# Layer two of a three-part kernel, regrouped into three sets of 512 tokens, with the clips taken from PSUM

## The edit

All 12 units of layer two are wide: three groups of four blocks, four units each. The four blocks of the first group are transposed in step 3 of layer one's last group, straight from the kept output; that output is now kept in rows of 384 with its last 64 features twice, so the gathering copies are gone and the keeping has one more ScalarE operation for each block. The masked third part of a block's rounding goes to a buffer of its own, and the low part is made by two subtractions. The clip is now the first operation behind the way in: it reads the PSUM bank and writes SBUF with a cap of 20 on the value instead of a cap on the exponential, and the exponential runs in place on SBUF. A unit's four clips come ahead of its four copies to SBUF, where a clip and a copy alternated; clips no longer wait for the exponentials or for the low parts. Blocks are rounded between a unit's exponentials and its logarithms, where it was behind the logarithms (unit 1 still does it there). The first copies of layer two wait for layer one's low parts rather than for its last matmuls. The last two weight splits move to behind units 1 and 2.

```diff
+
+    def turned_in(j):
+
+        if j == 1:
+            return (4, 2), (5, 3)
+        return ((j + 4, 0),) if 1 < j < 8 else ()
...
@@ -510,11 +510,13 @@
                 pool.tensor_tensor(act2_lo[:, half, p, :], hid[:, p, :], act2_hi[:, half, p, :],
                                    ALU.subtract).then_inc(low2, 1)
 
+        low_parts(0, 0)
+        low_parts(1, 1)
         split_low(pool, 14)
-        low_parts(0, 0)
+        low_parts(2, 0)
         split_low(pool, 15)
-        low_parts(1, 1)
-        with pool.Fori(1, G) as g:
+        low_parts(3, 1)
+        with pool.Fori(2, G) as g:
             low_parts(2 * g, 0)
             low_parts(2 * g + 1, 1)
...
+        def wide_high(n, src):
+
+            w, i = n // WB % 2, n % WB
+            cols_ = slice(i * L, (i + 1) * L)
+            act_.wait_ge(y2_turned, n + 1)
+            if n >= NB:
+                act_.wait_ge(x2_ready, n + 1 - NB)
+            act_.activation(wide_hi[w][:, :, cols_], src[:, 0:2 * P].rearrange("p (t n) -> p t n", t=2),
+                            ACT.Copy).then_inc(act_link, 1)
+            act_.activation(masked[:, n % NB, :], src[:, 2 * P:3 * P], ACT.Copy,
+                            scale=low_half[:, 0:1]).then_inc(y2_high, 1)
...
         def keep(g):
             act_.wait_ge(outs, RING + NP * (g + 1))
-            if isinstance(g, int) and g == 0:
-                for b in range(NB):
-                    act_.activation(x2_first[:, b, :].rearrange("p (n f) -> p n f", n=2),
-                                    acc[b][:, 2 * P:DM].unsqueeze(1).to_broadcast([P, 2, REM]),
-                                    ACT.Copy).then_inc(act_link, 1)
             for b in range(NB):
-                last = act_.activation(x2[:, bass.ds(2 * g + b, 1), :].rearrange("p a n -> p (a n)"), acc[b][:, 0:DM],
-                                       ACT.Copy)
+                to = x2[:, bass.ds(2 * g + b, 1), :].rearrange("p a n -> p (a n)")
+                act_.activation(to[:, 0:DM], acc[b][:, 0:DM], ACT.Copy).then_inc(act_link, 1)
+                last = act_.activation(to[:, DM:3 * P], acc[b][:, 2 * P:DM], ACT.Copy)
             last.then_inc(kept, 1)
...
                     next_high(c, 1)
-                if c is None and k == 5:
-                    for b in range(NB):
-                        x_high(y2_turned, score, b, b + 1, y2_high, early_hi)
+                if c is None and k in (4, 5):
+                    for turned in range(NB * (k - 4), NB * (k - 3)):
+                        wide_high(turned, first_turned[turned])
             if n is not None:
...
-        def exps(j, first=False):
-            for p in range(PU):
-                if first and p == PU - 1:
-                    split_high(act_, 14)
-                act_.wait_ge(in2_done, PU * j + p + 1)
-                if not first:
-                    act_.wait_ge(prod2, PU * j + p + 1 - PU)
-                act_.activation(soft[:, p, :], hidden2[p][:, :], ACT.Exp).then_inc(exps2, 1)
-
...
+        def exps(j):
             for p in range(PU):
                 act_.wait_ge(clipped2, PU * j + p + 1)
+                act_.activation(soft[:, p, :], soft[:, p, :], ACT.Exp).then_inc(exps2, 1)
+
...
+        def blocks_of(j):
+
+            for n, to in turned_in(j):
+                wide_high(n, hidden2[to])
+
+        def logs_and_tanhs(j, first=False):
+
+            if j > 1:
+                blocks_of(j)
+            for p in range(PU):
+                act_.wait_ge(exps2, PU * j + p + 1)
                 act_.activation(soft[:, p, :], soft[:, p, :], ACT.Ln, bias=1.0).then_inc(soft2, 1)
             if first:
                 keep(G - 1)
-            if block_ is not None:
-                wide_high(block_, hidden2[0])
+            if j == 1:
+                blocks_of(j)
             for p in range(PU):
                 act_.wait_ge(soft2, PU * j + p + 1)
                 act_.activation(soft[:, p, :], soft[:, p, :], ACT.Tanh).then_inc(tanh2, 1)
-
-        def highs_of(j, half, first=False):
-
-            for p in range(PU):
+                if first and p >= 2:
+                    highs_of(0, 0, True, (p - 2,))
+
+        def highs_of(j, half, first=False, tiles=range(PU)):
+
+            for p in tiles:
                 act_.wait_ge(prod2, PU * j + p + 1)
                 if not first:
                     act_.wait_ge(outs2, PU * j + p + 1 - 2 * PU)
                 act_.activation(act2_hi[:, half, p, :], hid[:, p, :], ACT.Copy).then_inc(high2, 1)
 
-        def finish(g):
-            act_.wait_ge(outs2, PU * 2 * (g + 1))
-            for b in range(NB):
-                act_.activation(out_sb[:, b, :], acc[b][:, 0:DM], ACT.Copy).then_inc(final_ready, 1)
-
-        exps(0, True)
+        def finish(w):
+            act_.wait_ge(stored, 16 * WB * w)
+            act_.wait_ge(outs2, PU * WB * (w + 1))
+            for i in range(WB):
+                act_.activation(out_sb[:, i, :], wide_acc[i][:, 0:DM], ACT.Copy).then_inc(final_ready, 1)
+
+        exps(0)
         logs_and_tanhs(0, True)
-        highs_of(0, 0, True)
-        split_high(act_, 15)
-        x2_high(1)
-        exps(1)
-        logs_and_tanhs(1)
-        highs_of(1, 1, True)
-        exps(2)
-        for b in range(NB):
-            wide_high(WB + b, turn2[b])
-        logs_and_tanhs(2)
-        finish(0)
-        highs_of(2, 0)
-        exps(3)
-        for b in range(NB):
-            wide_high(WB + NB + b, turn2[b])
-        logs_and_tanhs(3)
-        highs_of(3, 1)
-        for j in range(4, 12):
+        highs_of(0, 0, True, (2, 3))
+        for j in range(1, 12):
             exps(j)
-            logs_and_tanhs(j, False, WB + j if j < 8 else None)
-            if j == 4:
-                act_.wait_ge(stored, 16 * NB)
-                finish(1)
-            if j == 8:
-                act_.wait_ge(stored, 2 * 16 * NB)
-                act_.wait_ge(outs2, 8 * PU)
-                for i in range(WB):
-                    act_.activation(out_sb[:, i, :], wide_acc[i][:, 0:DM], ACT.Copy).then_inc(final_ready, 1)
-            highs_of(j, j % 2)
-        act_.wait_ge(stored, 2 * 16 * NB + 16 * WB)
+            logs_and_tanhs(j)
+            if j % PU == 0:
+                finish(j // PU - 1)
+            highs_of(j, j % 2, j == 1)
+            if j in (1, 2):
+                split_high(act_, 13 + j)
+        act_.wait_ge(stored, 2 * 16 * WB)
         for i in range(WB):
             act_.wait_ge(last_sum[i], 1)
             act_.activation(out_sb[:, i, :], wide_acc[i][:, 0:DM], ACT.Copy).then_inc(last_out[i], 1)
...
+
+        def wide_low(n, src):
+
+            w, i = n // WB % 2, n % WB
+            cols_ = slice(i * L, (i + 1) * L)
+            dve.wait_ge(y2_high, n + 1)
+            dve.tensor_tensor(wide_lo[w][:, 0:2, cols_], src[:, 0:2 * P].rearrange("p (t n) -> p t n", t=2),
+                              wide_hi[w][:, :, cols_], ALU.subtract).then_inc(low_begun, 1)
+            dve.tensor_tensor(wide_lo[w][:, 2, cols_], src[:, 2 * P:3 * P], masked[:, n % NB, :],
+                              ALU.subtract).then_inc(x2_ready, 1)
...
@@ -1014,9 +993,9 @@
                         weigh_scores(c, q, score if q < 2 else sums_banks)
                 residue(g, k)
                 if c is None:
-                    if k == 6:
-                        for b in range(NB):
-                            x_low(score, b, y2_high, b + 1, x2_ready, early_hi, early_lo)
+                    if k in (5, 6):
+                        for turned in range(NB * (k - 5), NB * (k - 4)):
+                            wide_low(turned, first_turned[turned])
                     low_part(dve, g, k)
...
-        def copy_out(p):
-
-            dve.wait_ge(in2_done, p + 1)
-            dve.wait_ge(exps2, p + 1)
-            dve.tensor_copy(hid[:, p, :], hidden2[p][:, :]).then_inc(copied2, 1)
-
-        def clip(j, p, first):
+        def copy_out(j, p):
 
             n = PU * j + p
             dve.wait_ge(in2_done, n + 1)
-            dve.wait_ge(exps2, n + 1)
+            if j > 0:
+                dve.wait_ge(low2, n + 1 - PU)
+            dve.tensor_copy(hid[:, p, :], hidden2[p][:, :]).then_inc(copied2, 1)
+
+        def clip(j, p, first):
+
+            n = PU * j + p
+            dve.wait_ge(in2_done, n + 1)
             if not first:
-                dve.wait_ge(low2, n + 1 - PU)
-                dve.tensor_copy(hid[:, p, :], hidden2[p][:, :]).then_inc(copied2, 1)
-            dve.tensor_scalar(soft[:, p, :], soft[:, p, :], EXP20, None, ALU.min).then_inc(clipped2, 1)
+                dve.wait_ge(prod2, n + 1 - PU)
+            dve.tensor_scalar(soft[:, p, :], hidden2[p][:, :], CAP, None, ALU.min).then_inc(clipped2, 1)
...
         split_low(dve, 12)
         split_low(dve, 13)
-        gather(1)
         clips(0, True)
-        dve.wait_ge(outs, RING + NP * G)
+        dve.wait_ge(highs, NP * G)
+        wait_low(dve, G - 1, NP - 2)
+        wait_low(dve, G - 1, NP - 1)
         for p in range(PU):
-            copy_out(p)
```

(249 more changed lines are left out.)

30 lines of the change are left out of this document (5 added, 25 removed).

## What the kernel has to compute

```python
def _moe_ref(x, w_in, w_out) -> np.ndarray:
    h = x @ w_in
    g = h - np.tanh(h)
    return (g @ w_out).astype(np.float32)
...
def _moe2_ref(x, w_in, w_out) -> np.ndarray:
    h = x @ w_in
    sp = np.where(h > 20.0, h, np.log1p(np.exp(np.minimum(h, 20.0))))
    g = h * np.tanh(sp)
    return (g @ w_out).astype(np.float32)
```

## The kernel as it stood

| | before |
|---|---|
| median of 3 runs | 412.28 us (412.24 to 419.23) |
| profiled execution | 413.11 us, span 411.3 us |
| PE busy | 405.1 us, 98% |
| DVE busy | 259.5 us, 63% |
| ACT busy | 277.6 us, 67% |
| POOL busy | 162.9 us, 40% |
| granted TensorE clock | 1.00 |

### Its profile

The page is one execution under the profiler, slowest core; times in us unless marked ns, Lnnn a source line. Parts: engine busy times, 40 slices in busy tenths (PEclk is TensorE's granted clock), DMA queues, the critical chain, the costliest instruction groups (busy, mean ns, idle before and its releaser), DMA issues.

```text
span 411.3 us, 10076 instructions
## 1 busy us (share of the span) xinstructions
PE 405.1 (98%) x3883; PEld 383.7 (93%) x3883; DVE 259.5 (63%) x534; ACT 277.6 (67%) x481; POOL 162.9 (40%) x130
## 2 busy tenths in 40 slices
PE   8999999999999999999999999999999999999997
PEld 4798999999999999999999999999989988998896
DVE  6788877695687759546366667865564465455460
ACT  4987657256525724632475798979779778887991
POOL 4468615223330522333068046551452254155243
PEclk9999999999999999999999999999999999999999
DMA  6994520450171049200422400000000000010001
GB/s 206 283 307 143 153 69 2 115 155 0 52 168 46 1 110 253 55 3 2 140 76 69 122 8 2 0 33 2 0 33 1 2 0 0 5 61 2 1 2 64
DMA packets 15827, 28.21 MB, mean 69 GB/s; under 512 B 2544, under 2 KB 8432, under 8 KB 15792
## 3 DMA queue, kind: packets, MB, share of 16 engines
q1 hardware_dynamic: 15404, 26.74, 22.7%
q10 hardware_dynamic: 388, 0.99, 0.8%
HBM read 25.73 MB, written 2.00 MB: 67 GB/s over the span
## 4 chain that ended last, share of the span: by engine, by line
PE 86%; ACT 5%; issue 4%; DVE 2%; POOL 1%; DMA 1%; ACTq 0%; DVEq 0%; POOLq 0%
PE bank L1243 41%; PE bank L1251 27%; PE bank L1496 10%; PE bank L1171 2%; PE bank L1186 2%; PE bank L1202 1%; ACT decay L549 1%; DMA qs<-q_t 1%; POOL act_lo L510 1%; PE bank L1212 1%; PE bank L1218 1%; PE bank L1472 1%; ACT soft L713 1%; ACT act_hi L728 0%; DVE top L810 0%
## 5 line engine op out<-in xcount | busy, mean ns | idle before, releaser
L510 POOL TENSOR_TENSOR act_lo<-hid,act_hi 128x512 fp32r<-128x512 f32 x48 | 65.9, 1405 | 96.0 <-ACT act_hi L728 96.0
L1243 PE MATMUL bank<-x_lo,wi_hi 128*128 128x256 f32 x330 | 87.2, 279 | 0.0
L1251 PE MATMUL bank<-wo_hi,act_hi 128*128 128x320 f32 x256 | 79.6, 311 | 1.1 <-DVE act_lo L234 1.0
L1251 PE MATMUL bank<-wo_hi,act_lo 128*128 128x320 f32 x256 | 79.1, 309 | 0.0
L1251 PE MATMUL bank<-wo_lo,act_hi 128*128 128x320 f32 x256 | 79.1, 309 | 0.0
L234 POOL TENSOR_TENSOR act_lo<-act,act_hi 128x512 fp32r<-128x512 f32 x28 | 36.2, 1292 | 101.5 <-ACT act_hi L576 101.5
L1243 PE MATMUL bank<-x_hi,wi_hi 128*128 128x256 f32 x220 | 63.9, 291 | 0.0
L1243 PEld LDWEIGHTS bank<-x_lo,wi_hi 128*128 128x128 f32 x330 | 62.1, 188 | 0.0
L1243 PE MATMUL bank<-x_hi,wi_lo 128*128 128x256 f32 x220 | 61.5, 280 | 0.0
L921 DVE TENSOR_TENSOR act<-bank,act 128x512 f32<-128x512 f32 x48 | 33.1, 689 | 42.3 <-ACT act L570 41.7
L576 ACT ACTIVATE act_hi<-act 128x512 fp32r<-128x512 f32 x48 | 30.4, 633 | 37.2 <-DVE act L921 37.2
(11 more groups left out here) (154 smaller groups left out, 933.7 us busy)
## 6 DMA issues: line engine op xcount, KB each, us to landing
stage<-w_out SPq DMA_DIRECT2D x8, 640.0 KB, 5.3
decay<-neg_top_rows SPq DMA_DIRECT2D x8, 512.0 KB, 3.8
stage<-w_in SPq DMA_DIRECT2D x6, 512.0 KB, 7.1
ks<-k_t SPq DMA_DIRECT2D x12, 160.0 KB
kt<-k_tok SPq DMA_DIRECT2D x6, 320.0 KB, 7.0
out<-out_sb SPq DMA_DIRECT2D x12, 160.0 KB, 1.9
v<-v_tok SPq DMA_DIRECT2D x5, 328.0 KB, 6.4
qs<-q_t SPq DMA_DIRECT2D x10, 160.0 KB
```

What stands on the lines that cost most here:

```text
L510: pool.tensor_tensor(act2_lo[:, half, p, :], hid[:, p, :], act2_hi[:, half, p, :], ALU.subtract).then_inc(low2, 1)
L1243: last = pe.matmul(dst, w, x, start=(n == 0), stop=(n == len(parts) - 1))
L1251: last = pe.matmul(dst[b][:, 0:DM], a[:, t], w[:, j, :], start=(first and n == 0), stop=(last_tile and n == 2))
```

## Forecast, written ahead of the run

The prediction took TensorE to bound the kernel throughout layer two. From 412.28 us it took 2.05 us (about 1.2 for narrow units, about 0.85 between layers) and added 1.55 us of waiting: 411.8 us, range 410.2 to 414.4.

## Measured

| | before | after |
|---|---|---|
| median, first set | 412.26 us (412.16 to 419.23, 4 executions) | 416.62 us (413.57 to 419.28, 4 executions) |
| profiled execution | 413.11 us, span 411.3 | 413.57 us, span 411.8 |
| granted clock there | 1.00 | 1.00 |
| PE busy | 405.1 us | 404.1 us |
| DVE busy | 259.5 us | 257.9 us |

What follows compares the result with a forecast made beforehand.

Steps and rivals of the forecast that it cites:

- The step on the seam: Between layers one and two: copies no longer wait for layer one's last matmuls, so TensorE's idle 238.95 to 239.79, about 0.85 us, goes.
- The narrow units: Four narrow units' ways in: wide matmuls take 7.29 us against 7.48, and 7.90 for unit 0's second half; about 1.2 us less.
- The wait ahead of unit 11: Units 10 to 11: first copy stands behind four clips, so TensorE waits for one clip, one copy and two hand-overs, 1.55 us.
- the chain of exponential, logarithm, hyperbolic tangent, rounding and low part from unit 10 to unit 11: Last logarithm chain: starts a clip, about 0.7 us, later, which was to hide under the wait ahead of unit 11.
- The way to slower that it feared: Layer two: transposed block waits for first copy, 0.3 us in each of units 2 to 7; late low parts, 1 us; 414.6 us.
- the base of the sum: Whole kernel: the 412.28 us from which the forecast subtracted 2.05 us and to which it added 1.55 us.

## Looking back

### Why the prediction was near in the sum and wrong against the measured time

**What was measured.** The first ratio, 1.0087 (416.62 us against a forecast of 411.8, range 410.2 to 414.4), is not a cost that the change brings each time. Repeated with 14 and with 12 executions (8 and 11 of them compared) on two chips, the same kernel gave 0.9997 (0.9970 to 1.0024) and 0.9993 (0.9953 to 1.0033). The main cause of the measured outcome is that two of the three executions compared in the first set ran part of their time at TensorE's lower clock (416.44 us at a mean clock of 0.995, 416.81 us at 0.988), while the third, at 1.00, took 413.57 us. Both kernels have such executions: of the kernel before, some took 413.9 to 417.5 us at mean clocks of 0.991 to 0.996. In the two profiles of the changed kernel that fell on one, the lower clock lay at 9 to 22 us (execution of 418.06 us) and at 24.6 to 28 us (414.11 us), in the attention's start, which the diff doesn't change; behind the new wait the clock stayed at 1.00. Where it lay in the two executions of the first set is not on record, so for them the cause is inferred, not shown.

**The change's own worth: about nothing.** The forecast was a sum of -0.5 us, from 412.28 to 411.8 us. The two profiles at a clock of 1.00 differ by +0.5 us in span, of which about 0.45 us is there by 36 us, ahead of every changed instruction in the layers. In the two repeats the executions at a clock of 0.999 or more had medians of 412.74 against 412.68 us and 412.91 against 412.73 us: +0.06 and +0.18 us. That is near the forecast, and the repeats' intervals, 0.3% to 0.4% to either side, can't tell -0.5 us from nothing; by the traces the terms below add up to about zero, because one of them was too large.

**The step on the seam was mis-sized.** The prediction took TensorE as idle from 238.95 to 239.79 us while VectorE made the first copy, and counted 0.85 us as won. The chain of waits names VectorE there, but TensorE was at work for 0.62 us of it: it transposed the next two blocks, six matmuls from 238.75 to 239.57 us, and waited only 0.22 us:

```profile
238.75 0.82 PE L1218 MATMUL bank<-ident,y 128*128 128x128 f32 x6
239.79 0.36 PE L1243 MATMUL bank<-early_hi,wi_hi 128*128 128x256 f32 x1 [0.22 <-DVE hid L1064]
```

Those lines are from TensorE's timeline of the kernel before. The transposes are still made, only earlier, inside layer one. So the term was 0.2 us and not 0.85.

**The narrow units: right.** Four ways in with 512 columns for each matmul instead of 256 were put at -1.2 us. Everything from layer two's first way in to the end of unit 10's became 1.96 us shorter, 1.30 us without the transposes that moved out of it. In that, the wait of 0.22 us on the seam went and one of about 0.15 us ahead of layer two's first way out came, so the wider matmuls are worth about 1.2 us. One reading in it was off without harm: the way in of 7.90 us, put down to unit 0, is unit 1's, and unit 0's took 7.68 us.

**The wait ahead of unit 11: right.** Forecast 1.55 us, measured 1.46 (378.74 to 380.20). With clips and copies alternating again in unit 10 alone, the wait was gone and the median of the executions at full clock was 411.66 us, beside 412.74 of the changed kernel. That is 1.1 us and not 1.5: behind the wait hides the chain of exponential, logarithm, hyperbolic tangent, rounding and low part from unit 10 to unit 11, which now starts with a clip of 0.70 us out of PSUM. The prediction had named this too, with about 0.7 us for the clip, and rightly added nothing for it.

**The way to slower that it feared didn't come.** The prediction gave 0.3 us for each of units 2 to 7, whose transposed block waits for a copy, and 1 us for late low parts at layer two's start. Between 230 us and unit 11 the changed kernel's TensorE waited once, for about 0.15 us, on a low part.

**What the prediction left out.** The step that failed is the base of the sum and its range: both took the measured executions to run at the full clock, as the profiled one of before did. The range, 410.2 to 414.4 us, held only doubts about the terms of the sum, and nothing for executions that run partly at the lower clock, which took 1 to 5 us more in either kernel; two of the three compared were such ones. The prediction also asked of a stand-still only its own length. In this kernel's three profiles that was enough, but only 0.4 us lay between it and a case where it was not: when the kernel before was made to wait 1.9 us at the same place, by moving unit 10's copies behind its clips, the next 32 matmuls took 9.12 us, where the changed kernel's took 7.52 behind its wait of 1.5 us, and the kernel was slower by the ratio 1.0042 (1.0011 to 1.0072). With the changed kernel's wait made 3.3 us long they took 10.35 us, and the ratio was 1.0149 (1.0098 to 1.0200).

**Still open.** Whether the changed kernel's wait of 1.5 us is now and then followed by the lower clock, in the first set's two long executions too. Its three profiles show none, but 7 of its 19 compared executions in the repeats had a mean clock under 0.999 against 13 of 58 of the kernel before, and only two of the seven were profiled.

### What to carry to other kernels

When a chain of waits names another engine, look at what the bounding engine did in the same stretch before counting it as idle; work may be hidden in it that only moves. Where two stages that share banks run back to back, release each bank as it is read and not after a pass over all of them: the reordering cost 1.1 us here at a single seam, and hid in every other one behind 7.04 us of matmuls. And before a difference of under one per cent is explained, time both kernels a dozen times and set executions of equal mean clock side by side: three compared executions gave +0.87% whose 95% interval excluded a ratio of 1, and nineteen in two repeats gave nothing. Equal mean clock is not a full safeguard: two executions of the kernel before read 1.00 and took 417.8 us.

### What the runs showed of the hardware

- What a stand-still of TensorE costs is not only its length. After 1.5 us without a matmul, in a stream otherwise gapless, the granted clock stayed at 1.00 in three profiles; after 1.9 us it went to 0.50 for about 3.5 us and the next 32 matmuls took 9.12 us instead of 7.52, 1.6 us more; after 3.3 us it went to 0.50 for about 7 us and they took 10.35 us, 2.8 us more. The Trainium skill, "TensorE: Matmul & The Clock Gate", Part 1 (the HAM clock gate), has a gate with just these two levels, 1.2 and 2.4 GHz, set by how busy the engine has been, and these rows agree with the two levels.
- The length of the wait alone doesn't decide. In the attention's start, where the matmuls are small, a wait of 0.95 us for the queries from 6.9 to 7.8 us was followed by a granted clock of 0.50 from about 9 to 22 us, and one of 1.7 us from 21.3 to 23.0 us by 0.50 from about 24.6 to 28 us, while the 1.5 us ahead of unit 11 brought none in the same two executions.
- The record of the clock can miss such a stretch. In the profiled execution with alternating clips and copies the granted clock reads 1.00 throughout, yet eight small matmuls near 10 us took 1.97 us; in the changed kernel's first profile the same eight took 1.11 us, and in the execution of 418.06 us, where the record reads 0.50 for them, 1.97 us as well. By unit 10 the execution with alternating clips and copies was 5.7 us behind the first profile (377.10 against 371.44 us). That it ran at the lower clock is inferred from these durations:

```profile
10.06 1.97 PE L1269 MATMUL bank<-top_parts,pick 128*128 128x128 f32 x8
```

```profile
8.27 1.11 PE L1266 MATMUL bank<-top_parts,pick 128*128 128x128 f32 x8
```

  The first of these fences is the alternating run, the second the changed kernel, both from TensorE's timeline. The caveats on HAM traces in Part 1 of the same page of the Trainium skill call the records of the clock unreliable; this case agrees.
